# Ranking groups of nine, six and three tiles, and another order at the end of the queries

## The diff under test

The groups are (0, 9), (9, 15), (15, 18) in place of (0, 6), (6, 12), (12, 15), (15, 18). GpSimd now sets the one-hot rows of all tiles before 15; VectorE set those of 12 to 14 before. The second group's `place` and `choose_first` stand at the step of the last centring. In that step VectorE normalises tile 15 ahead of the centring. TensorE transposes one half of tile 17 ahead of the sums of tile 16 and the other half behind them. The sums of tile 17 go to two `pj` banks, so that they do not wait for `nd` to be read, and the first inversion and the filler matmuls use other banks. ScalarE copies the embedded sums of unit 6 one step earlier, ahead of the first exponentials of the queries.

```diff
@@ -66,9 +66,8 @@
     HEADS = D // HD
-    RANKED = [(0, 6), (6, 12), (12, 15), (15, 18)]
+    RANKED = [(0, 9), (9, 15), (15, 18)]
     LAST = len(RANKED) - 1
-    EARLY = LAST - 1
     TA = 8
@@ -129,7 +128,7 @@
                 til_b = a("til_b", [P, T, 2, TILES], BF16)
-                lg = a("lg", [P, 2, 6, E])
+                lg = a("lg", [P, 2, 9, E])
                 rs = a("rs", [P, 4, T])
@@ -312,6 +311,10 @@
+        def sums_of(t, h):
+
+            return pj[h][:, :, :].rearrange("p a n -> p (a n)") if t == T - 1 else nd[:, h, :]
+
         def fetch(engine, n, part, expert=None):
@@ -484,7 +487,7 @@
                     weight_low(2, t - C_SLOT - 1)
-                for r in range(EARLY):
+                for r in range(LAST):
                     first, end = RANKED[r]
@@ -631,7 +634,7 @@
                     pe.wait_ge(kv_copied, UNITS)
-                else:
+                elif t < T - 1:
                     pe.wait_ge(x_set, t)
@@ -639,7 +642,7 @@
                         for b, rows in zip((first_b, second_b), SIDES):
-                            last = nc.tensor.matmul(nd[rows, h, cols], qp[:, n % FR, sg, j, rows],
+                            last = nc.tensor.matmul(sums_of(t, h)[rows, cols], qp[:, n % FR, sg, j, rows],
                                                     kvs[:, g * KD + j, b, sg, h * VE:(h + 1) * VE],
@@ -672,7 +675,7 @@
                     for i in range(2):
-                        last = nc.tensor.matmul(pj[1][:, 0, 0:1], rows, til0_b[:, t, i:i + 1], start=t + i == 0,
+                        last = nc.tensor.matmul(qt[0][:, 0, 0:1], rows, til0_b[:, t, i:i + 1], start=t + i == 0,
                                                 stop=t + i == T)
@@ -689,7 +692,7 @@
                 for _ in range(count):
-                    nc.tensor.matmul(pj[0][:, 0, :], ones[:, :], ones[:, :], start=True, stop=True)
+                    nc.tensor.matmul(pj[2][:, 0, :], ones[:, :], ones[:, :], start=True, stop=True)
@@ -700,11 +703,11 @@
                     project(m)
-                if m == KP + T:
-                    numerate(2 * (m - 2 - KP))
-                    numerate(2 * (m - 2 - KP) + 1)
                 if KP < m <= KP + T:
                     turn(2 * m - 2)
+                    if m == KP + T:
+                        numerate(2 * (m - 2 - KP))
+                        numerate(2 * (m - 2 - KP) + 1)
                     turn(2 * m - 1)
@@ -724,8 +727,7 @@
             pe.wait_ge(moved0, LAST)
-            pe.wait_ge(early_rows, RANKED[EARLY][0])
-            pe.wait_ge(rows_set, RANKED[LAST][0] - RANKED[EARLY][0])
+            pe.wait_ge(early_rows, RANKED[LAST][0])
             invert_first(0, RANKED[LAST][0])
@@ -954,7 +956,7 @@
                         save_turned(u)
-                    if s == 2 * (summed(u) + 3):
+                    if s == (2 * (summed(u) + 3) if u == UNITS - 1 else min(2 * (summed(u) + 3), KSTEPS + 1)):
                         save_embedded(u)
@@ -1110,7 +1112,7 @@
                 t = T - 1
-                totals = strided(nd[:, n, (E, HD)[n]:(E, HD)[n] + 1], (VE, HEADS // 2))
+                totals = strided(sums_of(t, n)[:, (E, HD)[n]:(E, HD)[n] + 1], (VE, HEADS // 2))
                 dve.wait_ge(numerated, 2 * t + n + 1)
@@ -1121,7 +1123,7 @@
                     dve.wait_ge(l_set, t - XO + 1)
-                values = nd[:, n, 0:4 * VE].rearrange("p (j c) -> p j c", c=VE)
+                values = sums_of(t, n)[:, 0:4 * VE].rearrange("p (j c) -> p j c", c=VE)
                 x_half = nc.vector.tensor_tensor(xo[:, t % XO, :, n, :], values,
@@ -1176,7 +1178,7 @@
                 dve.wait_ge(first_inverted, 1)
-                nc.vector.tensor_copy(source[:, 0:1], pj[1][:, 0, 0:1]).then_inc(first_source, 1)
+                nc.vector.tensor_copy(source[:, 0:1], qt[0][:, 0, 0:1]).then_inc(first_source, 1)
                 then(nc.vector.tensor_reduce(rs[:, 0, tt], eq, X, ALU.max))
@@ -1194,7 +1196,7 @@
                 rows_of = nc.vector.tensor_copy(rowf[:, tt], posi[:, 1, tt])
-                if r < EARLY:
+                if r < LAST:
                     rows_of.then_inc(placed, 1)
@@ -1207,10 +1209,13 @@
                 t = m - 2 - KP
+                if s == STEPS - 1:
+                    normalise(t)
                 if s < STEPS:
                 if odd and t >= 0:
-                    normalise(t)
+                    if s != STEPS - 1:
+                        normalise(t)
                     dve.wait_ge(x_set, t + 1)
@@ -1228,11 +1233,9 @@
                         route(r)
-                    if s == 2 * min(KP + end + 3, KP + T) + 1:
+                    if s == 2 * min(KP + end + 3, KP + T - 1) + 1:
                         place(r)
                         choose_first(r)
-                        if r == EARLY:
-                            rows(first, end)
             for n in range(2):
```

## The program it belongs to

```python
# attention with exponential features, per batch and head
proj = einsum('bhsd,df->bhsf', x, w_phi); proj -= max(abs(proj), -1)
phi(x) = concat([exp(proj), exp(-proj)], -1)
kv = einsum('bhsf,bhsd->bhfd', phi(k), v);  z = sum(phi(k), axis=2)
x = (phi(q) @ kv) / (phi(q) @ z + 1e-6)          # -> 2304 tokens x 512
# experts, top one of 8
logits = (x / |x|) @ (emb / |emb|).T / tau;  e = argmax(logits)
x = softmax(logits)[e] * (relu(x @ w1[e]) @ w2[e])  # 512 -> 1024 -> 512
# last stage
h = max(x @ w1, x @ w2, x @ w3)                  # 512 -> 768
out = h @ w_out                                  # -> 2304 x 512
```

## The kernel as it stood

| what | value |
|---|---|
| time, median of 3 (lowest to highest) | 794.53 us (794.34 to 795.23) |
| profiled execution: its time, its span | 797.76 us, 796.0 us |
| PE busy | 776.5 us (98%) |
| DVE busy | 353.0 us (44%) |
| ACT busy | 242.5 us (30%) |
| POOL busy | 265.5 us (33%) |
| L1074, maximum of one projected bank, DVE | 683 ns each, x72 |
| L1082, its centring, DVE | 691 ns each, x72 |
| chain that ended last | PE 89%, DVE 5%, issue 2%, DMA 1%, ACT 1% |

### One profiled run, no edit

One profiled execution on the slowest core, in us unless ns is written; L12 is line 12 of the kernel. 1 busy time (PEld: TensorE's weight loads), 2 busy tenths in 40 slices (PEclk: granted clock), 3 DMA queues, 4 the chain that ended last, 5 costly groups with the idle time before them and its releaser, 6 DMA issues.

```text
span 796.0 us, 16877 instructions
## 1 busy us (share of the span) xinstructions
PE 776.5 (98%) x6536; PEld 697.4 (88%) x6536; DVE 353.0 (44%) x683; ACT 242.5 (30%) x483; POOL 265.5 (33%) x261
## 2 busy tenths in 40 slices
PE   8999999789999999999999999999999999999996
PEld 7998988778888888888888889989999899999994
DVE  6676899775454354444544552212302223022120
ACT  6787766524221245022232200121111112111111
POOL 2131324337691599355565960010010000100001
PEclk9999999999999999999999999999999999999999
DMA  7754373136743366134334303010011100100001
GB/s 206 245 159 171 94 228 108 56 91 228 254 156 133 119 239 238 60 134 177 128 138 154 137 15 70 25 44 24 27 40 27 40 26 17 49 0 13 28 1 40
DMA packets 51846, 82.41 MB, mean 104 GB/s; under 512 B 6528, under 2 KB 28160, under 8 KB 51008
## 3 DMA queue, kind: packets, MB, share of 16 engines
q1 hardware_dynamic: 37008, 38.56, 15.3%
q10 hardware_dynamic: 10752, 31.56, 11.0%
q0 software_dynamic: 4016, 11.29, 4.3%
HBM read 65.39 MB, written 16.01 MB: 102 GB/s over the span
## 4 chain that ended last, share of the span: by engine, by line
PE 89%; DVE 5%; issue 2%; DMA 1%; ACT 1%; POOLq 0%; POOL 0%; DVEq 0%; SPq 0%; ACTq 0%
PE up L822 9%; PE up L824 9%; PE up L823 9%; PE hp L764 6%; PE yp L791 6%; PE hp L765 6%; PE hp L766 6%; PE yp L789 6%; PE yp L790 6%; PE kv L593 4%; PE pj L567 3%; PE ht L774 3%; PE nd L642 2%; PE op L838 2%; PE op L840 2%
## 5 line engine op out<-in xcount | busy, mean ns | idle before, releaser
L430 POOL TENSOR_TENSOR w<-raw,w 128x512 fp32r<-128x512 f32 x144 | 181.2, 1298 | 151.3 <-ACT w L942 148.8
L942 ACT CAST w<-raw 128x512 fp32r<-128x512 f32 x144 | 80.6, 619 | 187.7 <-DMA raw<-w 161.2
L535 POOL DMA_INDIRECT out<-os_,tag_s x18 | 17.5, 972 | 298.2 <-ACT os_ L1038 256.0
L1404 DVE TENSOR_TENSOR m<-up,m 128x384 f32<-128x384 f32 x36 | 20.1, 557 | 174.4 <-PE up L824 174.4
L822 PE MATMUL up<-yh,w 128*128 128x384 f32 x288 | 96.8, 336 | 0.0
L824 PE MATMUL up<-yh,w 128*128 128x384 f32 x288 | 96.4, 335 | 0.0
L823 PE MATMUL up<-yl,w 128*128 128x384 f32 x288 | 96.3, 334 | 0.0
L764 PE MATMUL hp<-w,xh 128*128 (+1 forms) x200 | 80.8, 404 | 1.3 <-DVE xl L1282 1.3
L1023 ACT COPY m<-up 128x384 f32<-128x384 f32 x36 | 17.4, 482 | 210.6 <-PE up L824 210.6
L789 PE MATMUL yp<-w,hh 128*128 (+1 forms) x200 | 80.5, 402 | 0.0
L765 PE MATMUL hp<-w,xl 128*128 (+1 forms) x200 | 78.6, 393 | 0.0
(11 more groups left out here) (211 smaller groups left out, 1440.8 us busy)
## 6 DMA issues: line engine op xcount, KB each, us to landing
raw<-w ACTq DMA_DIRECT2D x24, 1024.0 KB, 7.0
raw<-w SPq DMA_DIRECT2D x8, 1024.0 KB, 6.4
ys<-yo SPq DMA_DIRECT2D x25, 256.0 KB, 2.9
raw<-wx ACTq DMA_DIRECT2D x6, 1024.0 KB, 6.0
kr<-kx SPq DMA_DIRECT2D x24, 192.0 KB, 4.2
vs<-v SPq DMA_DIRECT2D x24, 192.0 KB, 3.9
qr<-qx SPq DMA_DIRECT2D x18, 256.0 KB, 4.2
xd<-xo SPq DMA_DIRECT2D x18, 256.0 KB, 2.8
```

The lines of the kernel that those rows point to most:

```text
L430: nc.gpsimd.tensor_tensor(half(m, LO)[:, cols], fetched(m)[:, cols], half(m, HI)[:, cols], ALU.subtract).then_inc(w_low, 1)
L942: nc.scalar.copy(half(n, HI)[:, cols], fetched(n)[:, cols]).then_inc(w_hi, 1)
```

## Expected

TensorE was taken to set the query loop's time, with everything behind it hanging on the last half of x. Terms: 0.8 + 1.2 + 3.7 - 0.8 = 4.9 us, giving 789.6 us; range 787.8 to 791.8 us, 8 times in 10.

## Measured

The kernel now needs 0.63% less time.

| | before | after |
|---|---|---|
| time, median (lowest to highest) | 797.58 us (794.34 to 800.06, 11 runs) | 792.59 us (790.74 to 796.3, 11 runs) |
| ratio of after to before | | 0.9937 (95% interval 0.992 to 0.9953) |
| profiled execution: time, span | 797.76 us, 796.0 us | 792.68 us, 791.0 us |

The change takes 5.0 us, 0.6%, off. The 11 runs of the kernel before include the three on record ahead of the change (median 794.53 us); the eight new ones, of 796.51 to 800.06 us, have a median of 798.45 us.

What follows compares the result with a forecast made beforehand.

Steps and rivals of the forecast that it cites:

- The copy of the embedded sums ahead of the exponential: Between query and key transposes: copy moved ahead of one exponential, so key transposes start when query transposes end; 0.8 us.
- One ranking group fewer in the query loop: Query loop: ranking matmuls and VectorE's small operations moved later; 0.9 us of TensorE's waits and 0.3 us of ranking, 1.2 us.
- The new order at the end of the queries: End of queries: normalisation before one centring, one transposition before the sums, last sums' own bank; last half of x 3.7 us earlier.
- What is given back by GpSimd's late one-hot rows: Before the first rank: first inversion waits for six one-hot tiles on GpSimd (3.50 us) and holds up the rank; 0.8 us lost.

## Afterwards

### Why the prediction was right in its sum and wrong in its time

The prediction was a gain of 4.9 us, hence 789.6 us, with 787.8 to 791.8 us as the range. The gain measured is 5.0 us (ratio 0.9937, interval 0.992 to 0.9953), but the time is 792.59 us, above the range.

**The main cause of the outcome.** The changed kernel is faster because the last half of x, from which everything behind the query loop starts, comes earlier: from the sums of tile 15 to its end 9.85 us, 14.14 us before. That 4.29 us is the largest term, about 2.9 us of it by the new order and groups and 1.4 us by the clock; 2.25 us is lost again before the first gather, where GpSimd gathers the first rows of x. The query loop adds 1.39 us, the copy 0.90 us, and the full clock at the first 24 expert matmuls 1.57 us. With the keys 1.14 us longer in this trace and 0.24 us less in the rest, the two spans differ by 0.90 + 1.39 + 4.29 - 2.25 + 1.57 - 1.14 + 0.24 = 5.00 us.

**The step that failed: the time to start from.** The forecast took the gain off 794.53 us, the median of three runs. With eight more runs its median is 797.58 us, 3.05 us higher, and 797.58 less the forecast gain is 792.7 us, 0.1 us from the measured time. Of 31 later runs, with a median of 797.35 us, only four were at or below 795.23 us, the highest of those first three. The profile had the warning: the profiled execution took 797.76 us, 3.2 us over that median, and every term of the sum was read from that slower execution. A range of 4 us had no room for it.

The low runs go with a higher granted clock. The mean granted TensorE clock of the 31 runs falls in two groups. In the nine runs at 0.998 the time is 794.27 to 796.23 us (median 795.25); in the 22 at 0.992 to 0.996 it is 796.52 to 800.34 us (median 798.05). The three traces of the kernel before have 0.994, 0.994 and 0.990. So the forecast took a gain read from an execution of the second group off a base that lies with the first. A run at 0.998 has little half clock to lose: the changed kernel's four runs at 0.997 and 0.998 have a median of 791.67 us, 3.6 us under those nine, and its other seven 793.12 us, 4.9 us under those 22. These groups are small and weren't made by an experiment. Why the first three runs were all low stays open: no clock is on record for them, and if they were like the later 31, three in a row would come about once in 470 times, an estimate from four in 31. In the traces the spread is 1.18 us in the keys and 0.98 us in the end of the queries, over three executions, none of them near 794 us.

**The copy of the embedded sums ahead of the exponential, forecast 0.8 us.** Right in mechanism and size: 0.90 us. All three kernels with the early copy need 3.80 us there, and all without it 4.70 us.

**One ranking group fewer in the query loop, forecast 1.2 us.** Right: 1.39 us, and with the three groups alone 1.38 us. TensorE's idle time between those events fell from 1.67 us to 0.71 us and its busy time from 66.02 us to 65.59 us, as one ranking of two is left there. The forecast had 0.9 us and 0.3 us for the two.

**The new order at the end of the queries, forecast 3.7 us.** Right in direction, and the size came near by luck: 4.29 us, of which about 1.4 us is the clock, no part of the reasoning. The sums of tile 16 take 2.25 us for 3.17, and the transposes behind them release the exponential after 0.69 us for 1.15. The order and the groups together are then worth about 2.9 us, less than forecast (an estimate from these durations). The forecast had the steps in the right order but didn't see that they lean on the groups. With the order at the end alone this stretch is 11.77 us, not 9.85: the place and one-hot rows of tiles 12 to 14 stand on VectorE for 2.1 us ahead of the last normalisation. That kernel's time isn't distinguishable from before (ratio 0.999, 0.9968 to 1.0012). The new groups take those operations to an earlier step and to GpSimd. The groups alone shorten the stretch by 0.68 us. Singly the two give 2.37 + 0.68 = 3.05 us there, together 4.29. But these traces differ in the clock too: with the groups alone the sums of tile 16 took 3.88 us. With the half clock taken out of each (the same estimate) the stretch is 12.8 us before, 11.8 us with either part alone and 9.85 us with both: about 1.0 and 0.9 us singly, 2.9 us together. So that the two lean on each other holds either way, on one trace of each variant.

**What is given back by GpSimd's late one-hot rows, forecast 0.8 us.** Right in where it starts, undersized nearly three times: 2.25 us. GpSimd's six rows (3.50 us) end at 156.74 us, 0.8 us after the last sums, and TensorE waits 0.93 us. The forecast stopped there. What it left out is first that after this wait TensorE's clock is at 0.50: the four filler calls (matmuls without a use of their own) ahead of the first rank take 1.89 us, 1.14 us before, and keep the rank 1.65 us behind the comparison that it needs; those behind it take 1.98 us, and the inversion of the last tiles waits for them. Second, the last store of x took 4.0 us, 2.57 us before, and this alone would have held the gather until about 5.1 us behind the last half of x, 1.4 us of the 2.25 (an estimate: the store's 4.0 us and the 1.0 to 1.1 us that the gather starts behind it in other traces). The two delays run side by side. With the rows of tiles 12 to 14 on VectorE again, the distance to the gather is 3.64 us, as before, with a store of 2.58 us. With the rows left late and the fillers ahead of the rank taken out it is 4.70 us, behind a store of 3.63 us. The two slow stores each have a packet of the instruction queue beside them that takes 1.5 and 1.0 us of one of the 16 DMA engines, about what the stores are longer by (1.4 and 1.1 us); this wasn't tested by an edit, and why the packet falls there stays open.

**What wasn't in the sum.** The first expert matmuls start at the full clock, 1.57 us. In all three traces of the kernel before they start at half clock, in the changed kernel and the four experiments on its parts at the full clock. The idle time of TensorE directly ahead of them is the same 0.99 us in both, so that wait isn't what decides. The three traces with the longest wait for the last centring, 3.05 us, have the slow start, those with 2.03 us or less have not; eight traces agree in that, and it wasn't tested. Slow sums of tile 16 don't decide it: with the groups alone they took 3.88 us, and the experts began at the full clock. The order at the end alone had the fast start in its trace, at 793.83 us, while its 12 runs reach 800.69 us at a mean granted clock of 0.991, so the start may come and go there. The Trainium skill, "TensorE: Matmul & The Clock Gate", section "What's actually happening", says that the engine is throttled by default and released by activity, and that how many matmuls run slow varies from run to run. The traces agree with both: each time that the sums of tile 16 are slow, a wait of 2.03 us or more stands ahead of them, and they took 3.17, 3.26 and 4.16 us in three executions of one kernel.

So the clock gave about 3.0 us that no term of the forecast had (1.4 us at the end of the queries, 1.57 us at the first experts). Against it stand 0.8 us too much for the new order, 1.45 us too little for the give-back (the half clock at the fillers is in it), and 1.14 us of longer keys; the other terms are off by 0.24 us or less each. The sum came out near the truth by luck. The near hit of 4.9 against 5.0 doesn't show that each term was known.

### What to carry to other kernels

Take the base of a forecast and its terms from the same kind of execution: where the profiled execution is 3 us off a median of three, compare the granted clocks and time it more often before subtracting. When work is moved to another engine so that the main engine gets done sooner, check when that other engine gets done against the new, earlier time, and price the filler matmuls behind the wait at both clocks (here 1.14 and 1.89 us for four calls). Before a difference between two traces is given to an edit, take out what the clock did in each. Two reorderings that meet on one queue should be costed together, as one may only pay when the other has cleared the queue.

### What the runs showed of the hardware that was not expected

- Two waits of TensorE as short as 0.93 us were followed by different clocks: half clock behind the one for GpSimd's rows in the changed kernel (0.50 from 158 to 160 us), full clock behind the 0.99 us wait ahead of the experts. With the fillers ahead of the rank taken out, the rank and the inversion behind a 0.92 us wait ran at their full-clock lengths (0.23 and 0.30 us), and the clock fell later: 0.62 and 0.53 from 160 to 164 us, where the 30 records of fillers took 5.22 us for 3.59.
- The half clock behind a shorter wait can last longer: the sums of tile 16 took 3.88 us behind 2.03 us of waiting, with the groups alone, and 3.17 us behind 3.06 us in the kernel before.
- Filler matmuls cost the most just when the clock had fallen: 1.89 us for eight records that take 1.14 us at the full clock.
- The last store of x, 256 KB, took 2.57 us in the kernel before, 4.0 us in the changed kernel and 3.63 us in it without the fillers ahead of the rank; in the last two one packet of the instruction queue, 16 KB, took 1.5 and 1.0 us of one DMA engine beside it.
